# Attention with sinks and a window, then two MLPs: another layout of heads, score products and sink keys

### What does this kernel compute?

```python
scores = (1.0 / np.sqrt(D)) * np.matmul(q, k.transpose(0, 1, 3, 2))
keep = (pos[None, :] < n_sink) | ((rel >= 0) & (rel < window))   # 4 sinks, window 128
scores = np.where(keep, scores, -1e9)
a = np.exp(scores - scores.max(-1, keepdims=True))
a = a / (a.sum(-1, keepdims=True) + 1e-09)
x = np.matmul(a, v)                    # laid out as 1536 tokens x 512
h = x @ w_in                           # 512 -> 2048
P = a0 + a1 * h + a2 * h**2 + a3 * h**3
Q = 1.0 + abs(b0) * abs(h) + abs(b1) * h**2
x = (P / (Q + 1e-06)) @ w_out          # 2048 -> 512
x = np.maximum(x @ w_in2, 0.0)**2 @ w_out2
```

### Which lines change?

- Two heads share the 128 partitions: head 2g lies on rows 0 to 63, head 2g + 1 on rows 64 to 127, and each element of q and k is loaded once.
- The scores of a head are three products of 64 rows (q high by k high, q low by k high, q high by k low), and the two heads of a pair take turns and write different banks.
- Each key block is 132 columns wide: 128 keys and the 4 sink keys of its batch. The mask leaves sinks visible once. The separate sink products, their maximum, shift and exponential are gone; only blocks that don't hold the sinks in their window (FAR) turn and weigh the sink columns.
- The first block of each batch handles one key block instead of two.
- VectorE scales, masks and takes the negated maximum in one operation; the exponential reads it directly.
- The splits of k are all on GpSimd. The first MLP's weights are split two tiles for a block, in another order (all of w_in first).
- Two score slots of two banks each instead of three of one.

```diff
-        q_raw = sb("q_raw", [128, LOADS, HEADS, BLK], scope=att)
-        k_raw = sb("k_raw", [128, LOADS, HEADS, BLK], scope=att)
-        q_hl = sb("q_hl", [128, QB, HEADS, BLK], f32r, scope=att)
-        k_hh = sb("k_hh", [128, KB, HEADS, BLK], f32r, scope=att)
-        k_ll = sb("k_ll", [128, KB, HEADS, BLK], f32r, scope=att)
+        q_raw = sb("q_raw", [128, LOADS, PAIRS, BLK], scope=att)
+        k_raw = sb("k_raw", [128, LOADS, PAIRS, SEG], scope=att)
+        q_hi = sb("q_hi", [128, QB, PAIRS, BLK], f32r, scope=att)
+        q_lo = sb("q_lo", [128, QB, PAIRS, BLK], f32r, scope=att)
+        k_hi = sb("k_hi", [128, KB, PAIRS, SEG], f32r, scope=att)
+        k_lo = sb("k_lo", [128, KB, PAIRS, SEG], f32r, scope=att)
...
-        mask = sb("mask", [128, 4, 2, BLK], bf16, scope=att)
-        p_sb = sb("p_sb", [128, P_RING, 2, 2, BLK], scope=att)
+        mask = sb("mask", [128, 6, 2, SEG], bf16, scope=att)
+        p_sb = sb("p_sb", [128, PB, HEADS, 2, SEG], scope=att)
         pt_sb = sb("pt_sb", [128, 2, 2, 2, BLK], scope=att)
-        ss2 = sb("ss2", [128, 2, HEADS, 2, NS], scope=att)
-        ss_sb = sb("ss_sb", [128, 2, HEADS, NS], scope=att)
         p_cat = sb("p_cat", [128, 3, SR], f32r, scope=att)
         pst_sb = sb("pst_sb", [3 * SR, BLK], f32r, scope=att)
-        nms = sb("nms", [128, 2, HEADS], scope=att)
-        mw = sb("mw", [128, 2, 2], scope=att)
-        nmax = sb("nmax", [128, 2, HEADS], scope=att)
+        nmax = sb("nmax", [128, PB, HEADS], scope=att)
...
-        S_BANK, S_RING = 4, 3
+        S_BANK, S_RING = 4, 2
         T_BANK, T_RING = 0, 2
         O_BANK, O_RING = 2, 2
-        X_BANK = 7
...
-        HALF = FT // 2
-        W_ORDER = [(0, f) for f in range(HALF)]
-        for f in range(HALF):
-            W_ORDER += [(1, f), (0, HALF + f)]
-        W_ORDER += [(1, f) for f in range(HALF, FT)] + [(m, f) for m in (2, 3) for f in range(FT)]
+        W_ORDER = [(m, f) for m in range(4) for f in range(FT)]
...
+            if i % NT == 0:
+                return slice(c, c + 1), (c,), 0
+            if c:
+                return slice(c - 1, c + 1), (c - 1, c), 1
+            return slice(0, KB, KB - 1), (0, KB - 1), 0
...
+        FAR = [i for i in range(NB) if i % NT >= 2]
...
-                    load_twice(dst, src, i, slice(0, HEADS), done[i % LOADS])
+                if i == LOADS:
+                    sp.wait_ge(first_split, 4)
+                elif i > LOADS:
+                    sp.wait_ge(k_split, i - LOADS)
+                sp.dma_start(k_raw[:, i % LOADS], k_f[i]).then_inc(k_in[i % LOADS], 16)
+                if i > LOADS:
+                    sp.wait_ge(q_split, i - LOADS)
+                sp.dma_start(q_raw[:, i % LOADS], q_f[i]).then_inc(q_in[i % LOADS], 16)
...
+            def split_k(i):
+                u = i % KB
+                pool.wait_ge(k_in[i % LOADS], loaded(i))
+                if i >= KB:
+                    pool.wait_ge(scored, PAIRS * (i - KB + 2))
+                nc.gpsimd.tensor_scalar(k_hi[:, u], k_raw[:, i % LOADS], 1.0, 0.0, ALU.mult, ALU.add).then_inc(k_cast, 1)
+                pool.wait_ge(k_cast, i)
+                nc.gpsimd.tensor_tensor(k_lo[:, u], k_raw[:, i % LOADS], fl(k_hi[:, u]), ALU.subtract).then_inc(k_split, 1)
 
             def split_q(i):
                 u = i % QB
                 pool.wait_ge(q_in[i % LOADS], loaded(i))
                 if i >= QB:
                     pool.wait_ge(scored, PAIRS * (i - QB + 1))
-                nc.gpsimd.tensor_scalar(q_hl[:, u], q_raw[:, i % LOADS], 1.0, 0.0, ALU.mult, ALU.add).then_inc(q_cast, 1)
+                nc.gpsimd.tensor_scalar(q_hi[:, u], q_raw[:, i % LOADS], 1.0, 0.0, ALU.mult, ALU.add).then_inc(q_cast, 1)
                 pool.wait_ge(q_cast, i)
-                low = slice(D, 2 * D)
-                nc.gpsimd.tensor_tensor(q_hl[low, u], q_raw[low, i % LOADS], fl(q_hl[low, u]), ALU.subtract).then_inc(q_split, 1)
-
-                pool.wait_ge(q_split, i)
-
+                nc.gpsimd.tensor_tensor(q_lo[:, u], q_raw[:, i % LOADS], fl(q_hi[:, u]), ALU.subtract).then_inc(q_split, 1)
+
+            split_k(1)
+            split_q(1)
...
-                cast_k(i)
+                split_k(i)
                 split_q(i)
-                if w < HALF:
+                while w < min(FT, 2 * (i - 1)):
                     split_weights(*W_ORDER[w])
...
-                for h in range(HEADS):
-                    last = nc.tensor.matmul(ps[:, X_BANK, h * 2 * NS:(h + 1) * 2 * NS], q_hl[:, i % QB, h, :],
-                                            ks_sb[:, b, h].rearrange("p a n -> p (a n)"), start=True, stop=True)
...
-                    pe.wait_ge(mw_ready, 2 * (p - S_RING + 1))
-                for a in range(2):
-                    h = 2 * g + a
-                    for kk in (k_hh, k_ll):
-                        last = nc.tensor.matmul(ps[:, bank, a * 2 * BLK:(a + 1) * 2 * BLK].rearrange("p (j k) -> p j k", j=2),
-                                                q_hl[:, i % QB, h, :], kk[:, blocks, h, :],
-                                                start=(kk is k_hh), stop=(kk is k_ll), skip_group_check=True)
+                    pe.wait_ge(masked, 2 * (p - S_RING + 1))
+                for n, (qq, kk) in enumerate(((q_hi, k_hi), (q_lo, k_hi), (q_hi, k_lo))):
+                    for a in range(2):
+                        rows = slice(D * a, D * (a + 1))
+                        bank = S_BANK + (2 * p + a) % (2 * S_RING)
+                        last = nc.tensor.matmul(ps[:, bank, 0:len(slots) * cols].rearrange("p (j k) -> p j k", k=cols),
+                                                qq[rows, i % QB, g, :], kk[rows, blocks, g, 0:cols], start=(n == 0), stop=(n == 2))
...
-                    for j in range(2):
+                    for j in range(len(window(i)[1])):
                         c = (2 * a + j) * BLK
-                        last = nc.tensor.transpose(ps[:, bank, c:c + BLK], p_sb[:, p % P_RING, a, j, :], ident[:])
+                        last = nc.tensor.transpose(ps[:, bank, c:c + BLK], p_sb[:, i % PB, 2 * g + a, j, 0:BLK], ident[:])
...
-                act.wait_ge(nmax_ready, p + 1)
+                i, g = divmod(p, PAIRS)
                 for a in range(2):
-                    h = 2 * (p % PAIRS) + a
-                    pair = p_sb[:, p % P_RING, a].rearrange("p j k -> p (j k)")
-                    nc.scalar.activation(pair, pair, ACT.Exp, bias=nmax[:, (p // PAIRS) % 2, h:h + 1], scale=SCALE).then_inc(p_ready, 1)
+                    h = 2 * g + a
+                    act.wait_ge(masked, 2 * p + a + 1)
+                    if len(window(i)[1]) == 1:
+                        row = p_sb[:, i % PB, h, 0, 0:BLK]
+                    else:
+                        row = p_sb[:, i % PB, h].rearrange("p j k -> p (j k)")
+                    nc.scalar.activation(row, row, ACT.Exp, bias=nmax[:, i % PB, h:h + 1], scale=-1.0).then_inc(p_ready, 1)
...
+                if g == 0 and i - 1 in FAR:
+
+                    k, own = FAR.index(i - 1), window(i - 1)[2]
+                    act.wait_ge(p_ready, 2 * PAIRS * i)
+                    if k >= 1:
+                        act.wait_ge(ps_turned, k)
+                    nc.scalar.activation(p_cat[:, 0:3:2, :].rearrange("p a (h n) -> p a h n", n=NS),
+                                         p_sb[:, (i - 1) % PB, :, own, BLK:SEG].unsqueeze(1).broadcast_to([128, 2, HEADS, NS]),
...
+                if i >= PB:
+                    dve.wait_ge(p_turned, p - PB * PAIRS + 1)
+                    if g == 0 and i - PB in FAR:
+                        dve.wait_ge(ps_cast, FAR.index(i - PB) + 1)
                 for a in range(2):
-                    nc.vector.tensor_tensor_reduce(out=p_sb[:, p % P_RING, a].rearrange("p j k -> p (j k)"), in0=ps[:, S_BANK + p % S_RING, a * 2 * BLK:(a + 1) * 2 * BLK],
-                                                   in1=mask[:, kind].rearrange("p j k -> p (j k)"), scale=1.0, scalar=-3.0e38,
-                                                   op0=ALU.add, op1=ALU.max, accum_out=mw[:, p % 2, a:a + 1]).then_inc(mw_ready, 1)
-
-            def sink_max(i):
-                dve.wait_ge(ss_copied, i + 1)
-                if i >= 2:
-                    dve.wait_ge(ps_cast, i - 1)
-                nc.vector.tensor_tensor(ss_sb[:, i % 2], ss2[:, i % 2, :, 0, :], ss2[:, i % 2, :, 1, :], ALU.add).then_inc(ss_summed, 1)
-                dve.wait_ge(ss_summed, i + 1)
-                nc.vector.reduce_max(nms[:, i % 2, :], ss_sb[:, i % 2], axis=AX.X).then_inc(nms_raw, 1)
-                dve.wait_ge(nms_raw, i + 1)
-                nc.vector.tensor_scalar(nms[:, i % 2, :], nms[:, i % 2, :], -SCALE, None, ALU.mult).then_inc(nms_ready, 1)
+                    h = 2 * g + a
+                    nc.vector.tensor_tensor_reduce(out=p_sb[:, i % PB, h].rearrange("p j k -> p (j k)")[:, 0:n],
+                                                   in0=ps[:, S_BANK + (2 * p + a) % (2 * S_RING), 0:n],
```

(148 more changed lines are left out.)

132 lines of the change are left out of this document (21 added, 111 removed).

### Where does the old version spend its time?

One profiled execution on the slowest core, in us unless ns is written; L12 is line 12 of the kernel. 1 busy time (PEld: TensorE's weight loads), 2 busy tenths in 40 slices (PEclk: granted clock), 3 DMA queues, 4 the chain that ended last, 5 costly groups with the idle time before them and its releaser, 6 DMA issues.

```text
span 697.7 us, 9037 instructions
## 1 busy us (share of the span) xinstructions
PE 657.7 (94%) x3252; PEld 552.2 (79%) x3252; DVE 468.5 (67%) x871; ACT 331.5 (48%) x614; POOL 200.2 (29%) x187
## 2 busy tenths in 40 slices
PE   3899898998799999999999998999999999999998
PEld 3888888986578888888877775788888888888886
DVE  5989999859999989998899999622223222232222
ACT  3556657744567767777566663311122111221112
POOL 5945474199920000000433349910000000000000
PEclk9889999999999999999999999999999999999999
DMA  7855665343310000000111113200001000010001
GB/s 161 196 126 122 155 145 107 84 121 99 98 47 0 1 0 1 1 0 1 46 57 47 49 46 94 88 0 1 1 0 62 0 1 1 0 62 0 1 1 60
DMA packets 49404, 36.29 MB, mean 52 GB/s; under 512 B 15056, under 2 KB 39632, under 8 KB 49360
## 3 DMA queue, kind: packets, MB, share of 16 engines
q1 hardware_dynamic: 49360, 35.71, 19.6%
HBM read 32.56 MB, written 3.15 MB: 51 GB/s over the span
## 4 chain that ended last, share of the span: by engine, by line
PE 65%; DVE 27%; ACT 3%; issue 2%; SPq 1%; DMA 1%; POOL 1%; DVEq 0%; ACTq 0%; POOLq 0%
PE ps L533 28%; PE ps L573 19%; PE ps L551 11%; DVE qs L877 4%; DVE pv L884 4%; DVE g_lo L941 3%; PE ps L475 3%; DVE qs L880 3%; DVE pv L869 2%; DVE p_sb L840 2%; DVE pv L867 2%; PE ps L439 2%; DVE ss_sb L848 1%; DVE ss_sb L905 1%; ACT g_hi L719 1%
## 5 line engine op out<-in xcount | busy, mean ns | idle before, releaser
L966 DVE TENSOR_TENSOR g_lo<-pv,g_hi 128x512 fp32r<-128x512 f32 x48 | 34.0, 708 | 183.0 <-ACT g_hi L753 183.0
L533 PE MATMUL ps<-x_hi,wi_hi 128*128 128x512 f32 x384 | 150.4, 392 | 0.0
L533 PE MATMUL ps<-x_hi,wi_lo 128*128 128x512 f32 x384 | 150.1, 391 | 0.0
L533 PE MATMUL ps<-x_lo,wi_hi 128*128 128x512 f32 x384 | 149.8, 390 | 0.0
L551 PE MATMUL ps<-g_hi,wo 128*128 128x512 f32 x384 | 131.8, 405 | 13.6 <-DVE g_lo L941 12.9
L573 PE MATMUL ps<-wo,g_hi 128*128 128x512 f32 x384 | 126.1, 391 | 0.0
L753 ACT ACTIVATE g_hi<-pv 128x512 fp32r<-128x512 f32 x48 | 30.3, 632 | 196.2 <-PE ps L573 192.4
L551 PEld LDWEIGHTS ps<-g_hi,wo 128*128 128x128 f32 x384 | 74.0, 193 | 35.9 <-DVE g_lo L941 10.2
L533 PEld LDWEIGHTS ps<-x_lo,wi_hi 128*128 128x128 f32 x384 | 72.7, 189 | 15.4
L533 PEld LDWEIGHTS ps<-x_hi,wi_lo 128*128 128x128 f32 x384 | 72.3, 188 | 15.2
L533 PEld LDWEIGHTS ps<-x_hi,wi_hi 128*128 128x128 f32 x384 | 72.3, 188 | 14.9
(11 more groups left out here) (88 smaller groups left out, 1047.2 us busy)
## 6 DMA issues: line engine op xcount, KB each, us to landing
raw<-in_w_in_dram SPq DMA_DIRECT2D x32, 256.0 KB, 2.6
raw<-in_w_out_dram SPq DMA_DIRECT2D x32, 256.0 KB, 2.6
k_raw<-in_k_f_dram SPq DMA_DIRECT2D x22, 256.0 KB, 4.7
q_raw<-in_q_f_dram SPq DMA_DIRECT2D x22, 256.0 KB, 5.5
v_sb<-in_v_t_dram SPq DMA_DIRECT2D x12, 256.0 KB, 3.4
out_dram<-raw SPq DMA_DIRECT2D x12, 256.0 KB, 2.6
k_raw<-in_k_f_dram SPq DMA_DIRECT2D x4, 128.0 KB, 2.9
q_raw<-in_q_f_dram SPq DMA_DIRECT2D x4, 128.0 KB, 3.0
```

The source lines that it names most:

```text
L533: last = nc.tensor.matmul(ps[:, bank, :], wt[:, f, w], xt[:, d, t], start=(k == 0), stop=(k == 3 * KT - 1))
L966: nc.vector.tensor_tensor(g_lo[:, n % 2, :], pv[:, n % 2, :], fl(g_hi[:, n % 2, :]), ALU.subtract).then_inc(glo2_done, 1)
```

### How fast was the old version?

| what | before |
|---|---|
| median of 3 runs | 699.67 us (695.67 to 701.52) |
| the profiled execution's span | 697.7 us |
| PE busy in the span | 657.7 us (94%) |
| PE weight loads busy | 552.2 us (79%) |
| DVE busy | 468.5 us (67%) |
| ACT busy | 331.5 us (48%) |
| POOL busy | 200.2 us (29%) |
| chain that ended last | PE 65%, DVE 27%, ACT 3% |

### What was predicted before the run?

The prediction took TensorE and VectorE together to bound the attention. Savings of 14 us (full blocks), 5 (second batch's first block), 8 (start) and 4 (first MLP) made 31 us off 699: 668 us, range 652 to 685.

### Did it help?

The kernel now needs 1.8% more time.

The changed kernel takes 710.05 us (median of 4 runs, 709.61 to 716.54); the kernel before takes 700.06 us beside it. The ratio is 1.0177, with a 95% interval of 1.0138 to 1.0215: 1.8% slower, clear of the noise, where 668 us had been forecast. The profiled execution's own time is 709.82 us and its span 708.1 us, beside 697.7 us before.

A forecast was written before the change was run, and what follows sets the result against it.

The forecast's parts named there:

- about 27 us less for the attention: Attention: nine full blocks at 1.6 us less, 14 us; second batch's first block, 5; the start, 8.
- The price of the narrow products: TensorE, attention block: 16 score products become 24 of 64 rows, 1.5 to 1.8 us if array halves overlap.
- the upper bound: TensorE, attention block: the 24 score products one after the other at 0.12 us each, 2.9 us.
- The block: TensorE's work in one attention block of 128 queries: from 10.8 us to 8.7 to 10.1, likeliest 9.2 with gaps.
- the values: TensorE, attention block: value products for four pairs of heads, 4 x 1.11 = 4.4 us.
- VectorE left the path: VectorE, attention: without key subtraction, sink sums and maxima, 6 to 7 us a block, off the path.
- GpSimd didn't become first: GpSimd, attention: key split and two weight tiles a block, near 8.3 us, close but not first.
- The gain in the first MLP: First MLP: 4 us less, since fewer weight tiles are left for GpSimd when it begins.
- The first block of the second batch: Attention: this block, now half as wide, takes 5 us less.
- The start: Start of the kernel: half the q and k bytes and a narrow first block, 8 us less.
- its own way to fail: Attention: narrower products leave TensorE at 1.2 GHz, block about 15 us, kernel near 745; slower overall given 0.03.

### Why was the prediction wrong?

It forecast 668 us, from 700, and 710 came. What it said of the work was near in sum; what it took for granted, TensorE's clock, was not.

**The main cause: TensorE worked through the attention at 1.2 GHz.** This is the step that failed: the forecast priced every product by its length in the trace of the kernel before, at 2.4 GHz, and counted about 27 us less for the attention. In the changed kernel a slot (scores, transposes and values of one pair of heads) takes 3.6 us until 113 us of the span and 2.0 us behind that. The kernel before had its 2.4 GHz from 41 us on. So the attention ended 12.9 us later in place of 27 earlier. The same changed kernel with its score products over 128 rows in place of 64, and nothing else changed, took 678.2 us, with the clock up at about 14 us; the kernel before with 64 rows in place of 128 took 762.8 us in place of 699.2.

**The second ingredient: a wait of 1.6 us in a block, which the forecast left out.** TensorE's transposes write to two banks in turn. The transpose of the sink columns had a bank of its own before (X_BANK in the diff); in the changed kernel it takes its turn in the two, behind that of x (the attention's output). So the next transposes of p get the bank of x, and TensorE idles until VectorE has masked two heads and subtracted x. By itself this is 10.8 us, in seven waits. With the two transposes swapped the kernel took 671.6 us, 38 less: in the traced execution the clock came up at 49 us, just where the changed kernel has its first wait, and held. With the wait put back behind the swap four executions took 708.2, 716.9, 745.9 and 746.9 us, with the clock up at 120 us in the one traced. With the wait left in and filled by idle products, whose results nobody reads, it took 682.2 us. So of the 38 us about 11 are the wait and the rest, by difference, the clock.

**How the two stand to each other.** Either one taken away gives back most: 678.2 us with full rows, 671.6 without the wait, 664.2 without both. Gaps alone do little: the kernel before, with 128 rows, idles for 1.8 us in a window of 17 and keeps its clock, and the changed kernel with full rows and its waits loses it for some 10 us in all. Nor is a gap needed: with 64 rows in the kernel before, TensorE was busy for 17.00 us in a window of 17 and stayed at 1.2 GHz until 122 us. And products of 64 rows can hold the clock once it is up: after the swap from 49 us to the end of the attention at about 121 us, and in the changed kernel from 113 us on through three of its waits. In that kernel with 16 idle products ahead of the second block, though, the clock rose at about 14 us and was lost at 51 us, 2 us behind a wait, and the kernel took 716.4 us. The Trainium skill says, in "TensorE: Matmul & The Clock Gate", section "What's actually happening", that throttled is the default and activity releases it, by how busy the engine has recently been. The traces agree that it starts at 1.2 GHz; they don't agree that busy is enough, as the 17.00 us of 17 above show. Why the clock comes up when it does in the kernels with 64 rows (at 36 to 122 us without a burst), and why the same wait loses it in one place and not in another, is not settled; nor was it tried which other property of the products it goes by.

**The price of the narrow products.** The 24 score products of a block were put at 1.5 to 1.8 us if the halves of the array overlap, 2.9 if not. At 2.4 GHz scores and transposes of a pair take 0.56 + 0.59 us, the transposes alone 0.44 (with full rows): 0.71 a pair, 2.8 a block. With full rows scores and transposes take 0.73 + 0.44 us, as long. With the three products of one head issued before those of the other the slots didn't change either, and the fastest execution took 709.4 us. So the upper bound was the truth, and the overlap bought nothing. The Trainium skill's section "Part 3: Packing small matmuls — row/col tiling" of the same page has matmuls on different row groups run at the same time; these products of 64 rows don't show it, with 1.15 us a pair for scores and transposes against 1.17 with all 128 rows.

**The block.** The likeliest was 9.2 us. At 2.4 GHz the changed kernel's block takes 10.4 us, and without the wait 8.6. So the sum over TensorE's work came within 0.6 us, in part by luck: the values were put at 4 x 1.11 = 4.4 us, a length read behind a wait, where a pair's eight products take 0.84 in both kernels when none precedes them, 3.4 a block; that made up for the 1.1 us by which the narrow products were underpriced. The wait was missed: with X_BANK gone the sink columns are a new entry in the order of the two banks, and following who uses which bank next would have shown it.

**What was right.** VectorE left the path but for the wait above: its busy time in a window of 17 us fell from 15.96 us to 9.31 after the swap, 4.7 us a block, where 6 to 7 were said. GpSimd didn't become first: 14.64 us of 17 there, 7.4 a block, where 8.3 were said. The gain in the first MLP was 2.5 us where 4 were said. The first block of the second batch takes 6.9 us after the swap, 3.9 less than a block before, where 5 were said. The start wasn't measured by itself. With the swap alone the whole forecast, 668 us, comes within 4 us of the 671.6 measured, again partly by luck: that kernel's block is 0.6 us shorter than forecast, and its clock was still down until 49 us where it was traced.

**The chance.** The prediction did name its own way to fail, that the narrower products leave TensorE at 1.2 GHz, with 745 us if for the whole attention, and gave slower 0.03. The kernel before had been in that state until 24 us and from 31 to 41 us, with TensorE at work, which was there to be read: its clock wasn't safe. Products half as tall, fewer other products and a new order were reason enough for a chance several times as large.

### What carries over to other kernels?

Before pricing TensorE's work at the rate of another kernel, ask whether the change takes rows or closeness away from the products that keep the clock up; here half the rows cost 64 us in one kernel and 32 in another, and bought nothing in length. When a ring of banks gets a new kind of entry, write down for each entry who uses its bank next and what that waits for. Once the length of equal products differs between two stretches of a trace, look for what came just before each change, and fill or remove the gap.

### What did the runs show of the hardware that was not expected?

- In these profiles the granted clock stands at 1.00 until the first change on record, even while TensorE is at 1.2 GHz: in the changed kernel four transposes take 1.05 us at 24.86 us with 1.00 shown, and 0.59 us at 118.38 us. The mean clock of the changed kernel's run, 0.975, hides some 100 us at half speed.
- TensorE can stay at 1.2 GHz for over 100 us without a pause when its score products use 64 of 128 rows: in the kernel before with its rows halved, from 19 to 122 us, with 75 products in a window of 17 us in which it was busy for 17.00.
- Six idle products of 512 columns in place of a wait of each block made a kernel 28 us faster (682.2 against 710.1 us).
- One wait of 1.6 us in a block of 8.6 us was worth 38 us: about 11 us of waits, and a clock that came up at 49 us in place of 113 in the executions traced.
- Products of 64 rows that alternate between the two halves of the array took as long as products of all 128 rows: 1.15 against 1.17 us for the scores and transposes of a pair.
